# Retention, routed experts and SoLU: one weight subtraction moved between two row gathers, and one weight load issued later

**Profiler page.** One profiled execution on the slowest core, in us unless ns is written; L12 is line 12 of the kernel. 1 busy time (PEld: TensorE's weight loads), 2 busy tenths in 40 slices (PEclk: granted clock), 3 DMA queues, 4 the chain that ended last, 5 costly groups with the idle time before them and its releaser, 6 DMA issues.

```text
span 562.7 us, 10202 instructions
## 1 busy us (share of the span) xinstructions
PE 517.1 (92%) x2892; PEld 267.2 (47%) x2893; DVE 361.7 (64%) x744; ACT 252.6 (45%) x326; POOL 263.0 (47%) x241
## 2 busy tenths in 40 slices
PE   8999954899799996899999999999997899999986
PEld 5999942444344442334444434444443344444432
DVE  3788869365885453545656556565557898888740
ACT  0159786002520265614514514453702577666643
POOL 1249791445983376815515524554724353522211
PEclk9999975899999998999999999999999899999999
DMA  8699957499689999995795795696565568664523
GB/s 305 238 421 354 366 212 297 114 186 244 140 180 230 269 301 236 288 229 129 225 237 130 220 246 130 175 274 94 118 133 155 104 153 185 151 164 95 112 58 92
DMA packets 145900, 112.40 MB, mean 200 GB/s; under 512 B 126736, under 2 KB 126864, under 8 KB 141264
## 3 DMA queue, kind: packets, MB, share of 16 engines
q1 hardware_dynamic: 133824, 55.84, 44.2%
q10 hardware_dynamic: 7488, 41.25, 21.2%
q0 software_dynamic: 4560, 14.95, 10.1%
HBM read 65.87 MB, written 15.47 MB: 145 GB/s over the span
## 4 chain that ended last, share of the span: by engine, by line
PE 60%; DMA 18%; DVE 11%; issue 5%; ACT 3%; SPq 2%; POOL 1%; DVEq 0%; ACTq 0%; POOLq 0%
PE bank L1216 26%; PE bank L1224 23%; DMA work<-work 12%; PE bank L1158 3%; PE bank L1106 2%; DMA work<-raw 2%; PE bank L1155 2%; PE bank L1141 2%; DVE work L953 2%; DVE bank L947 1%; PE bank L1165 1%; DMA rows<-qkv 1%; SPq L331 1%; DMA work<-rows 1%; DVE work L935 1%
## 5 line engine op out<-in xcount | busy, mean ns | idle before, releaser
L643 POOL TENSOR_TENSOR raw<-raw,whi 128x512 f32<-128x512 f32 x144 | 166.3, 1189 | 117.2 <-ACT whi L420 117.1
L1224 PE MATMUL bank<-whi,work 128*128 (+1 forms) x640 | 151.9, 381 | 15.2 <-DMA work<-work 9.4
L420 ACT ACTIVATE whi<-raw 128x1024 f16<-128x1024 f32 x72 | 71.4, 1048 | 121.8 <-PE bank L1216 64.4
L1224 PEld LDWEIGHTS bank<-whi,work 128*128 128x128 f16 x640 | 62.1, 98 | 93.4 <-issue 10.7
L1216 PE MATMUL bank<-whi,work 128*128 x448 | 101.3, 379 | 2.0 <-ACT work L504 1.1
L428 ACT ACTIVATE wlo<-raw 128x1024 f16<-128x1024 f32 x72 | 72.0, 1047 | 53.6 <-POOL raw L643 48.7
L935 DVE TENSOR_SCALAR work<-work 128x512 f16<-128x512 f16 (+1 forms) x57 | 41.0, 720 | 58.8 <-DMA work<-work 57.7
L1224 PE MATMUL bank<-wlo,work 128*128 (+1 forms) x320 | 76.6, 383 | 1.5 <-DVE work L935 1.5
L1216 PEld LDWEIGHTS bank<-whi,work 128*128 128x128 f16 x448 | 43.8, 98 | 55.5 <-issue 5.0
L714 POOL TENSOR_TENSOR raw<-work,raw 128x512 f16<-128x512 f32 x24 | 28.0, 1187 | 75.0 <-ACT raw L582 75.0
L947 DVE TENSOR_SCALAR_CACHE_REDUCE bank<-bank 128x1024 f32<-128x1024 f32 x28 | 34.4, 1230 | 38.2 <-PE bank L1216 38.2
(11 more groups left out here) (156 smaller groups left out, 567.1 us busy)
## 6 DMA issues: line engine op xcount, KB each, us to landing
raw<-weights ACTq DMA_DIRECT2D x36, 1024.0 KB, 5.9
rows<-qkv SPq DMA_DIRECT2D x24, 512.0 KB, 8.1
expert_out<-work SPq DMA_DIRECT2D x27, 256.0 KB, 2.6
x_by_tile<-work ACTq DMA_DIRECT2D x12, 256.0 KB, 5.0
out<-work SPq DMA_DIRECT2D x12, 256.0 KB, 2.1
expert_out<-rows SPq DMA_DIRECT2D x1, 1792.0 KB, 6.7
work<-work SPq DMA_TRANSPOSE x56, 3.6
rows<-x_by_tile,slot_tok POOLq DMA_INDIRECT x33, 4.5
```

Source lines behind the costliest of these rows:

```text
L420: last = nc.scalar.activation(whi[:, at + n:at + n + WC // 2], raw[:, j, n:n + WC // 2], ACT.Copy)
L643: last = nc.gpsimd.tensor_tensor(part, part, whi[:, at + n:at + n + 512], ALU.subtract)
L1224: last = M(into, part[:, k, :], w[:, bass.ds(at + (WHALF + k * DM), DM)], start=start and k == 0, stop=stop and k == KF - 1)
```

**Starting point.**

| what | value |
|---|---|
| median of 3 runs | 570.47 (556.37, 570.47, 582.1) |
| profiled execution, its own time | 564.75 |
| its span in the trace | 562.7 |
| mean granted clock of TensorE | 0.976 |
| PE busy | 517.1 (92%) |
| DVE busy | 361.7 (64%) |
| POOL busy | 263.0 (47%) |
| ACT busy | 252.6 (45%) |
| mean DMA rate | 200 GB/s |

**Reference program.**

```python
# retention: B=2, H=8, S=768, D=64
for t in range(S):
    state = gamma * state + einsum('bhd,bhe->bhde', k[:, :, t], v[:, :, t])
    y[:, :, t] = scale * einsum('bhd,bhde->bhe', q[:, :, t], state)
x = y as 1536 rows of 512
# routed experts: 8 experts, the best 2 for each row, w1 512x1024, w2 1024x512
noisy_logits = x @ w_gate + log1p(exp(x @ w_noise)) * noise
top2, top2_w = best two experts of each row, softmax over the two
for e in range(8):
    out[rows of e] += top2_w * (maximum(x[rows of e] @ w1[e], 0) @ w2[e])
# SoLU: w_in 512x1024, w_out 1024x512
h = out @ w_in
solu = h * softmax(h)
return layernorm(solu) * g_ln @ w_out
```

**Patch.** The subtraction of the last quarter of expert 1 (the second expert) leaves its place ahead of the gathers and stands between gathers 3 and 4. On ScalarE the low half of that quarter and the load that reuses its buffer (last quarter of expert 2) move behind the copies of the first two transposed tiles, and the load also waits until 16 gathers have landed. Expert 2's split comes after it in ScalarE's order.

```diff
@@ scalar
-            for j in range(4):
+            for j in range(3):
                 lo(1, 1, j)
                 reload(1, j)
             act.wait_ge(margin_done, 1)
...
             act.wait_ge(x1_turned[1], 1)
             nc.scalar.activation(flat(xpair[half(1)][1]), x0bank[1], ACT.Copy).then_inc(x1_copied[1], 1)
+            lo(1, 1, 3)
+            act.wait_ge(rows_gathered, 16)
+            reload(1, 3)
             act.wait_ge(tables_ready, 1)
@@ gpsimd
-            reduce_raw(1, 1, 3)
-
             for j in range(4):
                 pool.wait_ge(xs_stored[j], 16 * (NT // 4))
...
             for t in range(SLOTS + 2):
+                if t == 4:
+                    reduce_raw(1, 1, 3)
                 if t in (18, 20, 22, 24):
                     reduce_raw(2, 0, (t - 18) // 2)
                 gather_rows(t)
```

**Effect.** Change in run time: +3.1%.

With the change the kernel took 588.35 us (575.27 to 607.24, six runs) against 567.92 (556.37 to 584.35, six runs): a ratio of 1.031, 95% interval 1.016 to 1.046. Executions of either version differ by 5% among themselves, so every ratio here compares only the undisturbed ones, which of the six with the change are the two shortest (577.52 and 575.27). The profiled execution took 577.52, with a span of 575.7 against 562.7, 13.0 more.

The account below looks back on a forecast made before the run. TensorE, busy nearly without a gap, was taken to set the end. Stall +2.4, early loss +1 and return -1.5, less what is absorbed, gave about +1: 571.5 us, with 559 to 584 holding it 8 times in 10.

Parts of the forecast that it names:

- the mechanism: ScalarE's wait for 16 gathers delays expert 2's split, GpSimd's next subtraction, last gather, expert 3's load; TensorE stalls 2.4.
- the moved subtraction is free today: On GpSimd ahead of the gathers: the quarter's subtraction, about 4.7, costs nothing, since GpSimd then idles 14.69.
- the last gather lands some 6 later: On GpSimd: its next subtraction starts near 144.3 instead of 138.7, so the last gather lands some 6 later.
- part of it is absorbed: On TensorE: part of the 2.4 stall for expert 3's low half vanishes in a 4.37 transpose wait right behind.
- The 1 that was to be lost early: At the first tile: VectorE's work meets the moved subtraction, losing another 1.
- the 1.5 that I expected back: On VectorE: its 5.25 pass no longer runs beside a subtraction, so about 1.5 comes back.
- The other side: Transposes collide less with loads and gathers, and waits like the 4.37 go, several times over: 558; faster by over 2%: 0.13.

**Why the prediction was wrong.**

The forecast was 571.5 us (559 to 584), nearly no change, and the kernel took 588.35 against 567.92, 3.1% longer (interval 1.6% to 4.6%).

**The main cause of the loss.** ScalarE issues expert 3's first weight load only when all 33 gathers have landed, and the change makes them land 12.4 later. The load went out at 196.03 instead of 183.67, the second low half of expert 3 was ready at 219.99 instead of 207.43, and TensorE, which had needed it at 211.23 in the kernel before, stood idle for 8.19. A second execution of the change showed 7.84. Three comparisons of run times tie the loss to this load. With the whole change in place but the load issued at 28 gathers, the ratio was 1.006 (0.994 to 1.018) instead of 1.031. The same release in the kernel before made it slower, 1.014 (1.005 to 1.023), so an earlier load is no gain in itself; it only repaired the delay. And the kernel before, with nothing changed but this load held back to 199.05, showed a stall of 15.69 and took 580.64 against 569.73, a ratio of 1.022 (1.015 to 1.029). Held back to 194.10 only, the stall was 9.15, close to that of the change, but the ratio, 1.019 (0.994 to 1.045), has an interval that still holds no loss. So the late load is shown as a cause; that it is the whole of the 3.1% isn't.

**Right: the mechanism.** The forecast named this chain: 16 gathers, expert 2's split, the last gather, expert 3's load, its second low half, TensorE. The trace has every link of it.

**Wrong, though small: "the moved subtraction is free today".** The forecast looked only at GpSimd, which idles behind the old place for 14.69. But VectorE works there on the routing that the first gather waits for, and in the kernel before it ran beside the end of that subtraction (76.96 + 9.41 = 86.37). Two of its passes before, and the same two after, when GpSimd had ended at 66.25 + 15.22 = 81.47:

```profile
84.27 1.09 DVE L849 TENSOR_TENSOR small<-small,noise_sb 128x96 f32<-128x96 f32 x1
85.39 1.09 DVE L850 TENSOR_TENSOR small<-small 128x96 f32<-128x96 f32 x1
```

```profile
84.33 0.26 DVE L852 TENSOR_TENSOR small<-small,noise_sb 128x96 f32<-128x96 f32 x1
84.62 0.26 DVE L853 TENSOR_TENSOR small<-small 128x96 f32<-128x96 f32 x1
```

With the pass ahead of them (0.88 against 0.26) the change gained 2.3 on VectorE. VectorE had started that work 0.7 later (82.62 against 81.94), so the first gather began 1.6 earlier. This gain is a term that the forecast put at nothing. It varies: in two executions with the subtraction in its old place VectorE came late enough to miss it.

**The step that failed: "the last gather lands some 6 later".** It landed 12.4 later (the load that waits for it went out at 196.03 instead of 183.67), and 14.0 later counted from the first gather. Link by link:

| link | forecast | before | after |
|---|---|---|---|
| 16 gathers landed | 142 | 138.6 or a little earlier | 143.54 |
| next subtraction on GpSimd | 144.3 | 138.67 | 146.84 |
| last gather issued | about 185 (178.83 + 6) | 178.83 | 190.09 |
| expert 3's first load issued | 190 | 183.67 | 196.03 |
| its second low half ready | 213.6 | 207.43 | 219.99 |
| stall of TensorE on it | 2.4 | none | 8.19 |

Of the missing 6.4, 2.5 stood already at the next subtraction: 16 gathers took until 1.5 later than forecast, although the first had started 1.6 earlier, and the split began 1.22 behind the late load of expert 2, which ScalarE issues first. The rest came after the last subtraction. I carried the before-time of the last nine gathers over nearly unchanged, but they landed in 5.9 at the median instead of 4.5, the transposes beside them in 6.6 instead of 4.6, and from the end of the last subtraction to the load went 24.1 instead of 19.8 (196.03 - 171.95, 183.67 - 163.88). In the second execution of the change it was 23.7. What made these gathers slower no run isolates; that they met other transfers than before is my reading.

The stall is what is left over after a slack of 211.23 - 207.43 = 3.8. Of a delay of 6.2 the forecast could take off 3.8; of the measured 12.6 there is 8.8 left. TensorE was 0.9 late already at the end of the tenth tile (212.13 against 211.20) and started 0.3 after the half was ready, which leaves the stall of 8.19. An error of a factor of two in the delay became one of more than three in the stall.

**Half right: "part of it is absorbed".** The eleventh tile began 9.1 later than before (220.33 against 211.23), and the twelfth only 2.3 later (232.01 against 229.70), as waits of 4.37 and 1.61 for transposes were gone, and the slower matmuls behind the first (2.62 and 2.90 for eight instead of 1.89). It was then given back. The fourteenth began 12.2 later (264.10 against 251.88): TensorE waited 2.09 and 4.93 around transposes that took 8.62 and 15.29 to land. That expert 4's loads, which had moved as well, made them late is likely, not shown.

How much of the loss the stall carries can't be read from one stage time. From the first gather to the filler matmuls ahead of the last expert tile's second product went 310.8 in the one trace of the kernel before, 325.0 and 323.1 in two of the change, and 327.0 and 323.6 with the load late by 10 and 15 and nothing moved. But 324.5 went with the change and the load issued at 30 gathers too, where the stall was gone (0.7) and waits for transposes, 17.0 the longest, stood in its place.

**Small terms.** The 1 that was to be lost early came out at about 0.8: VectorE's pass that met the moved subtraction took 1.10 instead of 0.29, and from the first tile's start to the third's went 19.1 instead of 18.3, by a wait of 0.66 for a transpose; that the one brought the other isn't shown. Of the 1.5 that I expected back, where VectorE's 5.25 pass no longer ran beside a subtraction, nothing stayed: a later subtraction met VectorE at 167.16 instead (4.95 for a pass of a kind that takes 0.28), and TensorE waited 1.22 and 1.58 behind it. The Trainium skill says in "SBUF — State Buffer", section "SBUF: two separate sides", that a VectorE instruction in a two-port mode, or with two inputs in SBUF, and a GpSimd instruction contend for a common pair of ports, an exclusive lock that the first to start holds for its whole instruction. The trace agrees in that VectorE stood blocked: the 4.95 ends at 172.11, just behind the subtraction's end at 171.95. It doesn't show a lock given up after one instruction, since VectorE waited through all four of the subtraction's, 1.1 each.

**The other side.** The strongest way out was given as a gain by fewer collisions, 558. Waits for transposes did move (the 4.37 went, others came), but the time went the other way.

**What stays open.** The median of the change rose by 20, the profiled execution by 13, and the median with the load held back to 199.05, with a stall twice as long, by only 11. So the change has a further price, or its six runs were unlucky: in a second session its shortest run was 1.5% above the shortest of the kernel before, and in the first 3.4%. In the traces of the longer executions transposes and 1 MB loads hold each other up. With the wait for 16 gathers alone, one wait of TensorE for a transpose was 26.1 and the ratio was 1.021 (0.998 to 1.044), with a wait of only 0.68 for the low half; that this wait has a price of its own isn't excluded. With the change and the load at 30 gathers, one such wait was 17.0, and its four runs went from 565.89 to 603.53. Whether the change makes such collisions more frequent, beyond the stall, isn't settled by these runs, and with the subtraction moved alone (567.59 to 590.34) its own price isn't either.

**What to carry to other kernels.**

Look for the wait that ties a later stage to the end of an earlier one ("all gathers landed"), and measure the slack behind it (here 3.8) before moving anything into that earlier stage. Ask also what other engines do beside the piece in its old place, here VectorE, which ran three passes 2.3 faster without it. And a piece that cost its own engine nothing where it stood (ahead of 14.69 of idle time) isn't free inside a serial queue whose end releases a load. When a delay is carried along a chain of transfers, don't carry their old durations with it; give the result a spread of a factor of two and see on which side of the slack it falls. If a load is to be held back, try to hold back that load only, not the engine that has the next expert's split behind it in its order; no run here tried it.

**What the runs showed of the hardware.**

- A long idle stretch costs TensorE more than its length. In the 15.69 stall the granted clock fell to 0.50, which is 1.2 of 2.4 GHz, and the 16 matmuls behind it took 6.27 instead of 3.62. The price isn't in proportion to the length: behind stalls of 7.84, 8.19 and 9.15 they took 6.03, 4.94 and 5.17. The Trainium skill, "TensorE: Matmul & The Clock Gate", section "What's actually happening", has an idle array at 1.2 GHz. The trace agrees, with the 0.50.
- A DMA transpose that runs beside 1 MB loads, though in another queue, can take many times its usual 3.6 (the median before, where the longest took 16.1): with the change and the load at 30 gathers, two of them took 27.2 at the median between 209 and 240, and the four loads beside them 21.2 instead of 5.9. Waits of over 7 for a transpose stood in the traces of seven of the ten, of the kernel before with its load at 28 gathers too (13.05). Executions of one kernel differ by more than the whole effect of the change; that these waits are what differs is likely, not shown.
- VectorE's passes lengthen beside a GpSimd subtraction: two f32 passes with two inputs took 1.09 each instead of 0.26, and an f16 pass of a kind that takes 0.28 took 4.95 beside four subtraction instructions of 4.48 together.
- Four runs of the kernel with the most delayed load lay within 578.22 to 584.55, less than any other version's spread; its trace had the stall of 15.69 and no wait for a transpose over 2.74 in the expert stage. Why they lie so close isn't known.
